# Spreading the gate over the gaps of the mixes, and opening the third half-batch of attention earlier

**Profiler page.** One profiled execution on the slowest core, in us unless ns is written; L12 is line 12 of the kernel. 1 busy time (PEld: TensorE's weight loads), 2 busy tenths in 40 slices (PEclk: granted clock), 3 DMA queues, 4 the chain that ended last, 5 costly groups with the idle time before them and its releaser, 6 DMA issues.

```text
span 735.4 us, 21763 instructions
## 1 busy us (share of the span) xinstructions
PE 701.9 (95%) x9800; PEld 673.8 (92%) x9800; DVE 417.4 (57%) x733; ACT 258.0 (35%) x514; POOL 62.1 (8%) x123
## 2 busy tenths in 40 slices
PE   4769979999999999999999999999999999999998
PEld 4668968999999999999999999999999998989998
DVE  4789769862884358561785339652686515331312
ACT  1445644323524153233424144243333234321211
POOL 3401102000110011000110010100111000000000
PEclk9969989999999999999999999999999999999999
DMA  8655320014000221024000141023000001000000
GB/s 225 218 192 175 98 85 2 3 58 117 34 4 19 72 84 40 3 58 117 33 3 2 58 117 38 3 55 101 20 34 3 1 10 38 1 1 1 33 0 33
DMA packets 17565, 40.23 MB, mean 55 GB/s; under 512 B 2336, under 2 KB 8480, under 8 KB 17472
## 3 DMA queue, kind: packets, MB, share of 16 engines
q1 hardware_dynamic: 17408, 38.77, 17.4%
q10 hardware_dynamic: 64, 0.07, 0.0%
HBM read 32.93 MB, written 4.72 MB: 51 GB/s over the span
## 4 chain that ended last, share of the span: by engine, by line
PE 90%; DVE 5%; ACT 2%; DMA 1%; issue 1%; SPq 0%; POOL 0%; DVEq 0%; ACTq 0%
PE acc L661 13%; PE acc L662 13%; PE acc L663 13%; PE hps L661 13%; PE hps L663 11%; PE hps L662 11%; PE aps L469 4%; PE aps L635 2%; PE aps L616 2%; PE aps L480 1%; PE aps L593 1%; PE aps L571 1%; DMA QK<-in_q 1%; PE aps L487 1%; DVE QK L1134 1%
## 5 line engine op out<-in xcount | busy, mean ns | idle before, releaser
L1352 DVE SCALAR_TENSOR_TENSOR hid_l<-hps,hid_h 128x384 fp32r<-128x384 f32 x96 | 53.5, 557 | 189.8 <-ACT hid_h L1020 189.3
L1020 ACT ACTIVATE hid_h<-hps 128x384 fp32r<-128x384 f32 x96 | 47.2, 492 | 208.7 <-PE hps L663 208.6
L661 PE MATMUL hps<-in_h,w_h 128*128 128x384 f32 x288 | 98.8, 343 | 0.8 <-DVE in_l L1334 0.8
L663 PE MATMUL hps<-in_h,w_l 128*128 128x384 f32 x288 | 96.8, 336 | 0.0
L662 PE MATMUL hps<-in_l,w_h 128*128 128x384 f32 x288 | 96.8, 336 | 0.0
L662 PE MATMUL acc<-w_l,hid_h 128*128 128x384 f32 x288 | 96.7, 336 | 0.0
L661 PE MATMUL acc<-w_h,hid_h 128*128 128x384 f32 x288 | 96.6, 335 | 0.0
L663 PE MATMUL acc<-w_h,hid_l 128*128 128x384 f32 x288 | 96.4, 335 | 0.0
L1134 DVE TENSOR_TENSOR QK<-QK,T 112x768 f32<-112x768 f32 x80 | 77.1, 973 | 11.8 <-PE aps L469 10.1
L1473 POOL TENSOR_TENSOR T<-T 112x384 f32<-112x384 f32 (+4 forms) x80 | 43.6, 548 | 460.0 <-DVE QK L1141 239.6
L982 ACT ACTIVATE tmp<-hps 128x384 f32<-128x384 f32 x64 | 31.5, 493 | 135.5 <-PE hps L663 135.4
(11 more groups left out here) (134 smaller groups left out, 1233.2 us busy)
## 6 DMA issues: line engine op xcount, KB each, us to landing
QK<-in_k SPq DMA_DIRECT2D x16, 336.0 KB, 4.1
QK<-in_q SPq DMA_DIRECT2D x16, 336.0 KB, 4.9
T<-in_alpha SPq DMA_DIRECT2D x16, 336.0 KB, 4.5
vt<-in_v SPq DMA_DIRECT2D x16, 288.0 KB, 3.1
raw<-in_w_ch SPq DMA_DIRECT2D x6, 768.0 KB, 7.0
out<-x SPq DMA_DIRECT2D x24, 192.0 KB, 2.0
QK<-in_q_odd SPq DMA_DIRECT2D x16, 168.0 KB, 4.0
raw_k<-in_w_k SPq DMA_DIRECT2D x3, 512.0 KB, 4.4
```

Source lines behind the costliest of these rows:

```text
L661: pe.matmul(o, a[0], b[0], start=first, stop=False)
L663: return pe.matmul(o, a[1], b[0], start=False, stop=last)
L1020: nc.scalar.activation(hid[0][:, f % 2, :], hps[f % 2][:, 0:HT], ACT.Relu).then_inc(s_rel2, 1)
L1352: nc.vector.scalar_tensor_tensor(out=hid[1][:, f % 2, :], in0=hps[f % 2][:, 0:HT], scalar=0.0, in1=hid[0][:, f % 2, :].bitcast(F32), op0=A ...
```

**Starting point.**

- time, median of 3 runs: 737.0 us (736.26 to 738.31)
- profiled execution: time: 737.14 us
- profiled execution: span: 735.4 us, 21763 instructions
- PE busy in the span: 701.9 us (95%)
- DVE busy: 417.4 us (57%)
- ACT busy: 258.0 us (35%)
- POOL busy: 62.1 us (8%)
- chain that ended last, by engine: PE 90%, DVE 5%, ACT 2%, DMA 1%, issue 1%

**Task.**

```python
for t in range(S):                                   # gated linear attention, per batch and head
    state = alpha[:, :, t, :, None] * state + np.einsum('bhd,bhe->bhde', k[:, :, t], v[:, :, t])
    y[:, :, t] = np.einsum('bhd,bhde->bhe', q[:, :, t], state)
...
xk = mu_k * x + (1.0 - mu_k) * x_prev                # channel mix, x_prev is the token before
xr = mu_r * x + (1.0 - mu_r) * x_prev
k = np.maximum(xk @ w_k, 0.0)                        # 384 -> 1024
v = k * k @ w_v                                      # 1024 -> 384
r = 1.0 / (1.0 + np.exp(-(xr @ w_r)))
x = r * v
...
h = xt @ U @ V                                       # token mix over 768 tokens, rank 32
u = x + h.transpose(0, 2, 1)
out = u + np.maximum(u @ w_ch1, 0.0) @ w_ch2         # 384 -> 1536 -> 384
```

**Change tried.**

- The gate behind the first half was three DVE operations in one piece behind the second sum of the second half's mix for r. It is now three separate operations: behind the first low part of the mix for r, behind its last low part, and behind the first low part of the mix for k. Each gate product of a second half waits for its own operation of the gate (`s_x1`) instead of all three.
- The third half's even diagonal is written to the two `hps` banks instead of `aps`, and runs on PE behind the sums of y of the second half, in front of the last `add` of the first channel mix. The shared pass of levels 1 and 2 runs behind that last `add`, in front of the gate products; it stood behind the first hidden product of the second half. On DVE, the updates of K and Q and the copy of the diagonal of the third half now stand in front of the mix for r of the second half; they stood behind its mixes.
- Q's update of the second half (`double(1, 0, g)`) goes in two parts into gaps of the first half's mix for r, instead of behind it.
- ACT takes over two copies of y to xT from DVE in the second half (`keep_odd`, `keep_rest`).
- One low part of a weight moves from the first channel mix to later, and the plans are adapted.

```diff
 
             return y_split(n)[e * HS:e * HS + D, :]
 
+        def x_odd(n):
+
+            return 3 if n == 1 else 2 * (n + 1)
+
         def opens(n):
 
             return n == 0
...
             return slice(at * HS, at * HS + D)
 
         def bank(n, lev, e):
-            if (n == 1 or n > 2) and lev == 0:
+            if n > 0 and lev == 0:
                 return hps[e]
             if opens(n):
                 return opening[{0: (3, 4), 3: (3, 4), 4: (0, 1), 5: (2, 3), 6: (0, 1)}[lev][e]]
...
         LOW_ORDER = ([NR, NR + 1, NR + NK, NR + NK + 1] + [n for i in range(2, NK) for n in (NR + i, NR + NK + i)] +
                      [NE + i for i in range(N1 - 2)] +
                      [W2_LOW[0], W2_LOW[1], W2_LOW[2], NE + N1 - 2, NE + N1 - 1, W2_LOW[3], W2_LOW[4], W2_LOW[5]])
-        N_OPENING = 2 * NK + N1 - 2
+        N_OPENING = 2 * NK + N1 - 3
 
         def low_ready(eng, n):
 
...
                         loaded(pe, n, s_ldq, g)
                         loaded(pe, n, s_ldk, g)
                         if g == 0 and n == 2:
-                            pe.wait_ge(s_x, n)
-                            pe.wait_ge(s_xe, 4)
+                            pe.wait_ge(s_rel, F1)
                         for cc in range(NC):
                             for z in range(2):
                                 for e in range(2):
...
                         mm.then_inc(s_dg[g], 1)
                     yield
                     yield
-                if n == 1:
-                    pe.wait_ge(s_x, 1)
-                    pe.wait_ge(s_xe, 2)
+                if n in (1, 2):
+                    pe.wait_ge(s_x, n)
+                    pe.wait_ge(s_xe, x_odd(n - 1))
                 for g in range(2):
                     loaded(pe, n, s_ldo, g)
                     pe.wait_ge(s_qk[g], LV * n + 1)
-                    if g == 0 and n in (1, 2):
-                        kept(pe, n, 0, 1)
                     for cc in range(NC):
                         if g * NC + cc == 2 * NP:
                             pe.wait_ge(s_low, n + 1)
...
 
                 def gate_product(t):
                     if half == 1:
+                        pe.wait_ge(s_x1, HC * (s - 1) + t + 1)
                         if t == 0:
-                            pe.wait_ge(s_x1, HC * s)
                             pe.wait_ge(s_fin, NC * b + 1)
                     else:
                         ge(pe, s_fin, NC * (b - 1) + t + 2)
...
                         low_ready(pe, NR + f // 2)
                     if f >= 2:
                         pe.wait_ge(s_rel, F1 * s + f - 1)
-                    elif 2 < s + 1 < 2 * NB:
+                    elif 1 < s + 1 < 2 * NB:
                         kept(pe, s + 1, 0, f)
                     elif half == 0:
                         ge(pe, s_fin, NC * (b - 1) + HC + 1)
...
             step = stepper(steps)
             from_states(0)
             step(2)
-            channel_mix(0, 0, step, FIRST_PE)
+            third = attention(2)
+
+            def third_ahead():
+                next(third)
+                yield
+                next(third)
+                next(third)
+                yield
+
+            channel_mix(0, 0, step, FIRST_PE, third_ahead())
             run(steps)
             for b in range(NB - 1):
-                steps = attention(2 * b + 2)
+                steps = attention(2 * b + 2) if b > 0 else third
                 step = stepper(steps)
                 channel_mix(b, 1, step, BESIDE1 if b > 0 else THIRD, first_g(b, False))
                 token_mix(b, step, BESIDE_T)
...
                 act.wait_ge(s_y, 3 * n + 2)
                 if n == 1:
                     keep_split(n, 0).then_inc(s_yc, 1)
-                    act.wait_ge(s_y, 3 * n + 3)
-                    keep_rest(n, 0, False)
-                    keep_rest(n, 1, True).then_inc(s_x, 1)
                 else:
                     keep_split(n, 0)
                     keep_split(n, 1).then_inc(s_yc, 1)
-                    act.wait_ge(s_y, 3 * n + 3)
-                    for e in range(2):
-                        keep_rest(n, e, False)
-                    keep_rest(n, 0, True)
-                    keep_rest(n, 1, True).then_inc(s_x, 1)
+                act.wait_ge(s_y, 3 * n + 3)
+                keep_rest(n, 0, False)
+                keep_rest(n, 1, True)
+                if n == 1:
+                    act.wait_ge(s_xe, x_odd(n))
+                keep_rest(n, 1, False)
+                keep_rest(n, 0, True).then_inc(s_x, 1)
                 yield
 
             def attend_first(steps):
...
                     act.wait_ge(s_x, s + 1)
                     act.wait_ge(s_split, 32 * (s + 1))
                     if s < 2:
-                        act.wait_ge(s_xe, 2 * (s + 1))
+                        act.wait_ge(s_xe, x_odd(s))
                     ge(act, s_prev, s)
 
                 for i in range(KT):
...
                 if b == 0:
                     steps = together(steps, last_weights(), LAST, N1)
                 step = stepper(steps)
-                channel_mix(b, 1, step, BESIDE1 if b > 0 else THIRD)
+                channel_mix(b, 1, step, BESIDE1 if b > 0 else THIRD_ACT)
                 token_mix(b, step, BESIDE_T)
                 mlp(b, 0, step, BESIDE2, lambda: act.wait_ge(s_out, F1 * (2 * b + 2)), lambda: mix(b + 1, 0, 0))
                 run(steps)
...
                     if not opens(n):
                         for g in range(2):
                             double(n, 0, g)
+                            if n == 1 and g == 0:
+                                yield
                     yield
                 for g in range(2):
                     double(n, 1, g)
                     if g == 0:
                         dve.wait_ge(s_lv[1], (LV - 1) * n + 1)
-                    elif n > 2:
+                    elif not opens(n):
                         yield
                     keep(n, 1, g)
-                if n < 3:
+                if opens(n):
                     yield
                 for e in range(2):
                     kept(dve, n, 1, e)
...
                 rows = slice(HS, HS + D)
                 dve.wait_ge(s_y, 3 * n + 2)
                 nc.vector.tensor_copy(y_split(n)[rows, :], y_all[rows, 0:HT]).then_inc(s_xe, 1)
+                if n > 0:
+                    return
                 dve.wait_ge(s_y, 3 * n + 3)
                 nc.vector.tensor_copy(xT[rows, 0, 1:1 + HT], y_all[rows, HT:2 * HT])
                 nc.vector.tensor_copy(
...
                 keep_odd(0)
                 next(other)
 
-            def mix(b, half, what, between=lambda: None):
+            def mix(b, half, what, gap=lambda: None):
 
 
                 s = 2 * b + half
...
                     nc.vector.scalar_tensor_tensor(
                         out=tmp[:, i % 2, :], in0=xT[:, i, 1:1 + HT], scalar=mu[:, what, i:i + 1],
                         in1=tmp[:, i % 2, :], op0=ALU.mult, op1=ALU.add).then_inc(s_mix, 1)
-                    if i == 1:
-                        between()
                     if i > 0:
                         low(i - 1)
+                    if i == 1:
+                        gap()
                 if what == 1:
                     if half == 0:
                         nc.vector.tensor_copy(xT[:, :, 0:1], xT[:, :, HT:HT + 1]).then_inc(s_prev, 1)
                     else:
                         nc.vector.memset(xT[:, :, 0:1], 0.0).then_inc(s_prev, 1)
                 low(KT - 1)
-
-            def channel_mix(b, half, step, plan, finish, late=lambda f: None):
+                if what == 0:
+                    gap()
+
+            def channel_mix(b, half, step, plan, finish, late=lambda f: None, gap=lambda: None):
                 s = 2 * b + half
-                mix(b, half, 1)
+                mix(b, half, 1, gap)
                 step(plan[0])
                 for f in range(F1):
                     step(plan[1 + f])
...
                     else:
                         dve.wait_ge(s_out, F1 * (s + 1))
                     nc.vector.tensor_tensor(x1[:, c, :], acc[t][:, 0:DM], x1[:, c, :], ALU.mult).then_inc(s_x1, 1)
+                    yield
 
             def low_u(b, half):
 
...
             steps = together(attention(1), lows(), LOWS, N_OPENING - 2)
             step = stepper(steps)
             attend_first(levels(0), steps)
-            mix(0, 0, 0)
-            next(steps)
-            channel_mix(0, 0, step, FIRST_DVE, lambda: mix(0, 1, 0, lambda: gate(0, 0)))
+            mix(0, 0, 0, lambda: next(steps))
+            third, first_gate = attention(2), gate(0, 0)
+
+            def finish_first():
+                next(third)
+                next(third)
+                mix(0, 1, 0, lambda: next(first_gate))
+
+            channel_mix(0, 0, step, FIRST_DVE, finish_first)
             run(steps)
             for b in range(NB - 1):
-                steps = attention(2 * b + 2)
+                steps = attention(2 * b + 2) if b > 0 else third
```

(18 more changed lines are left out.)

**Outcome.** The kernel needs nearly the same time, 0.22% less.

| | before | after |
|---|---|---|
| time, median of 20 runs each | 737.58 us | 735.48 us (733.96 to 737.9) |
| ratio after to before, 95% interval | | 0.9978 [0.9969, 0.9987] |
| span of the profiled execution | 735.4 us | 732.7 us |

The account below looks back on a forecast made before the run. The prediction took TensorE to bound the kernel nearly everywhere, with idle or slow time to win at the seam. Its terms, 1.85 + 1.30 + 1.1 - 0.5 = 3.75 us less, gave 733.4 us, range 731.8 to 735.4 us.

Parts of the forecast that it names:

- The opening's Q update in gaps I count as nothing: In the opening: moving Q's update into gaps of the first half's mix was counted as 0 us.
- Pass and wait off the path, less 0.5 us for a wait that they had hidden: At the seam: shared pass (1.85 us) and wait before it (1.30 us) leave the path; 0.5 us returns at first `add`.
- Spreading the gate, less the late mix: At the seam's two mixes: about 1 us net saved after a 0.7 us late start; hidden product 1.1 us earlier.
- The clock is the uncertain term: At the seam's gate products: TensorE's clock may stay low, ending them about as late as before, costing about 1 us.
- ACT's copies, later stages as shifted left: After the seam: later stages just start earlier, their pieces keeping their places; no size, and ACT's copies got no term.

**Why the prediction was wrong.**

The forecast was 3.75 us less, to 733.4 us, from the seam alone. Measured were 1.6 us by the ratio (1.0 to 2.3 us), with a median of 735.48 us, just above the range's end of 735.4 us; a second timing of the same kernel gave 735.82 us. The direction was right, the size was off by more than half. The main cause: the change gained 1.7 to 2.7 us at the seam between the first and the second half, and lost 1 to 1.5 us in the opening, where the forecast had counted nothing. With the opening alone put back the kernel took 734.60 us, inside the forecast's range.

The opening is here the stretch from the first gate product of the first half, near 48 us, to the `add` of its seventh hidden piece, near 91.5 us; the seam is the stretch from there to the first hidden product of the MLP, near 151 us. A gate or hidden product is the matmuls that multiply the mix by w_r or by w_k, an `add` the one that multiplies the squares by w_v.

- **"The opening's Q update in gaps I count as nothing."** This is the step that failed most. The new opening alone, put on the kernel before, made it 1.5 us slower (ratio 1.0021, 0.5 to 2.6 us); the kernel after with the old opening has a ratio of 0.9965, where the kernel after has 0.9978 and 0.9984. In the traces the opening took 43.5 us on average as it was (four traces) and 44.5 us as changed (seven). The diff's new `yield` puts one level 1 copy of VectorE behind the first hidden low part, and TensorE waits 0.5 us for it at 63 us; with that copy alone put back the wait is gone. This follows from the diff, had I laid out the pieces for the opening as I did for the seam. The rest is TensorE's clock: after 3.7 us or more of idle time its first gate matmuls run at 1.2 GHz, each costs 0.16 us more, and there were 12 of 27 on average with the old opening (four traces) and 15.6 with the new one (seven). The spread of a single kernel is as large (12 and 17 in two traces of the kernel before). So the loss as a whole is shown by the times, 0.3 to 0.4 us of it by the wait, and why more matmuls should fall into the low clock stays open. I also did not see that a mix made shorter there gains nothing while TensorE at 1.2 GHz is the bound behind it: from its second gate product near 50 us to the hidden product near 57 us TensorE waited for nothing, before and after.
- **Pass and wait off the path, less 0.5 us for a wait that they had hidden** (2.65 us). Measured from the first hidden product to the first `add`: 6.49 and 6.13 us before, 4.47 and 4.02 us after, so 2.0 to 2.1 us. The wait that I priced at 0.5 us measures 1.1 and 0.7 us in the two traces: the chain hidden product, relu, square, low part has nothing of TensorE's beside it but one more hidden product. In the first trace GpSimd's product also lengthened VectorE's square from 0.56 to 0.89 us; in the second it had ended before. With the pass put back behind the hidden product the seam grew by 0.5 to 0.8 us only, of 1.85 us.
- **Spreading the gate, less the late mix** (1.1 us). Right in kind, too large in size: against the mean of the two traces of the kernel before, the first hidden product came 1.0 us sooner behind the seventh `add` in the first trace of the kernel after, but only 0.2 us sooner in the second, where 17 gate matmuls ran at 1.2 GHz. The gate alone on the kernel before gave 1.5 us (ratio 0.9980), nearly all that the whole change gives; all of the change but the gate gave nothing (0.9998), since its new opening took what the third half's work gained. The mix was forecast to be 0.7 us late and was 0.8 us late in the first trace. But without the third half's work in front of it its start follows the transfer, which varied by 0.6 us from trace to trace, and with that work VectorE's queue sets it, so against the earlier transfers it is late by up to 1.3 us.
- **"The clock is the uncertain term."** It was, but at the wrong place. That a low clock would let the gate products end about as late as before came true in the second trace (18.75 us behind the seventh `add`, against 18.81 and 19.05 us). But at the seam that costs 0.3 us of the result and not 1 us (56.75 and 57.09 us with 0 and 17 matmuls at 1.2 GHz), since VectorE is the bound behind it. In the opening the clock moves the time by more: with the idle time filled and no matmul at 1.2 GHz, the stretch from the first gate product to the first hidden product took 8.29 us, with 9 of them 8.73 us, with 20 of them 10.47 us. That the number of matmuls at the low clock differs from run to run of one kernel is also what the Trainium skill states (TensorE: Matmul & The Clock Gate, Part 1: The HAM clock gate (the "warmup" mystery)); these traces agree, with 12 and 17 for the kernel before and 11 and 20 for the one after.
- **ACT's copies, later stages as shifted left.** Both held. With the copies back on VectorE the seam was as short (56.53 us), and from the first `add` to the MLP the traces run in parallel but for 0.2 us.

As a sum: about 2.3 us at the seam (59.2 us on average over three traces with the old seam, 56.9 us over four with the new one) less 1.0 to 1.5 us in the opening makes 0.8 to 1.3 us; measured were 1.6 us (1.0 to 2.3 us). The kernel after with the old opening gives the seam's part alone: 0.9965, or 2.6 us. With TensorE's idle times filled as well the kernel took 733.44 us (0.9952 [0.9935, 0.9969]), the fastest median of these runs, though the times don't set it apart from the one without fillers.

**What to carry to other kernels.**

Lay out every place that a diff touches, also those that it names in passing: a `yield` more in a generator moves all later pieces of that half against the plan. When work is taken out from between two links of a chain, price the whole chain that it had hidden, not just the last link. When one traced pair shows more than the timed runs do, compare several traces by stretches, and count the matmuls at each clock before crediting a difference to the change.

**What the runs showed of the hardware.**

- Where TensorE had idled in front of the opening's gate products, for 3.7 us in eight traces and 4.3 to 5.3 us in four, between 9 and 20 of its next 27 matmuls took 0.52 us or more each instead of 0.34 us, and the number differed from trace to trace of one kernel. In the four with the longer idle time it was 17 to 20. Ten extra matmuls of 384 columns in that idle time left none of the 27 at the low clock, in one trace; 34 of 128 columns, which filled it and 5 us more, left 11, also in one trace. A stretch's mean granted clock missed this at times: the trace of the new opening alone shows 1.00 from 48 to 56 us while 16 matmuls took 0.52 us or more. The durations are the surer sign.
- A matmul of the high part of a weight (fp32r) with 128 columns was not three times cheaper than one with 384. At the low clock the starts of the 34 short ones lay 0.21 us apart, those of 384-column ones 0.32 us; at the high clock it was 0.11 us (20 of them in 2.34 us) against 0.18 us (6 of them in 1.23 us).
- VectorE's square of the first hidden piece (384 columns) took 0.84 to 0.89 us in the four traces in which it started just behind the start of a GpSimd product, and 0.54 to 0.56 us where no such product ran beside it.
